# A new order of gates, scale tile, values and token split in the experts part of a fused attention, mixer and experts kernel

**Profile.** The page is one execution under the profiler, slowest core; times in us unless marked ns, Lnnn a source line. Parts: engine busy times, 40 slices in busy tenths (PEclk is TensorE's granted clock), DMA queues, the critical chain, the costliest instruction groups (busy, mean ns, idle before and its releaser), DMA issues.

```text
span 767.7 us, 16141 instructions
## 1 busy us (share of the span) xinstructions
PE 713.8 (93%) x6764; PEld 651.4 (85%) x6764; DVE 329.6 (43%) x748; ACT 247.9 (32%) x728; POOL 177.7 (23%) x212
## 2 busy tenths in 40 slices
PE   6889999999999999999999999998888998798886
PEld 3667878889999999999999999997777888687765
DVE  4556574745270261302212223156535545553552
ACT  3445444543150211202102012053534444253351
POOL 5676564621030040000000004304111401411010
PEclk9889998999999999999999999999989999999999
DMA  7765353303030000000000000000000000010011
GB/s 224 208 190 178 119 167 101 103 22 111 1 137 1 1 1 1 1 1 1 0 1 1 1 1 28 1 1 1 1 1 14 29 21 2 27 35 1 15 49 62
DMA packets 34919, 35.66 MB, mean 46 GB/s; under 512 B 2656, under 2 KB 24352, under 8 KB 34848
## 3 DMA queue, kind: packets, MB, share of 16 engines
q1 hardware_dynamic: 34848, 34.64, 14.6%
HBM read 29.91 MB, written 4.72 MB: 45 GB/s over the span
## 4 chain that ended last, share of the span: by engine, by line
PE 82%; DVE 7%; issue 4%; ACT 3%; POOL 1%; DMA 1%; SPq 1%; DVEq 0%; ACTq 0%; POOLq 0%
PE psum L671 75%; PE psum L890 2%; PE psum L736 1%; PE psum L723 1%; DVE nmx L1360 1%; PE psum L916 1%; PE psum L771 1%; DVE scw L1395 1%; ACT pTh L951 1%; DVE pTl L1158 1%; PE psum L731 1%; DMA v_rows<-v 1%; ACT p_e L1096 1%; DVE outs L1426 0%; DVE xl L1158 0%
## 5 line engine op out<-in xcount | busy, mean ns | idle before, releaser
L1044 ACT ACTIVATE hh<-psum 128x384 fp32r<-128x384 f32 x72 | 35.4, 492 | 235.3 <-PE psum L671 235.2
L671 PE MATMUL psum<-uch,wc1h 128*128 128x384 f32 x288 | 96.8, 336 | 0.0
L671 PE MATMUL psum<-ucl,wc1h 128*128 128x384 f32 x288 | 96.3, 334 | 0.0
L671 PE MATMUL psum<-uch,wc1l 128*128 128x384 f32 x288 | 96.2, 334 | 0.0
L671 PE MATMUL psum<-hh,wc2h 128*128 128x384 f32 x288 | 96.2, 334 | 0.0
L671 PE MATMUL psum<-hl,wc2h 128*128 128x384 f32 x288 | 96.2, 334 | 0.0
L671 PE MATMUL psum<-hh,wc2l 128*128 128x384 f32 x288 | 96.2, 334 | 0.0
L1242 DVE SCALAR_TENSOR_TENSOR hl<-psum,hh 128x384 fp32r<-128x384 f32 x72 | 40.1, 557 | 110.1 <-ACT hh L1044 110.1
L1277 DVE TENSOR_TENSOR U<-psum,U 128x384 f32<-128x384 f32 x24 | 13.4, 557 | 107.9 <-PE psum L671 107.9
L1096 ACT ACTIVATE p_e<-psum,nmx 128x128 f32<-128x128 f32 (+4 forms) x72 | 39.2, 548 | 48.4 <-DVE nmx L1360 48.4
L671 PEld LDWEIGHTS psum<-uch,wc1h 128*128 128x128 f32 x288 | 54.1, 188 | 0.3
(11 more groups left out here) (180 smaller groups left out, 1651.0 us busy)
## 6 DMA issues: line engine op xcount, KB each, us to landing
v_win<-v SPq DMA_DIRECT2D x64, 80.0 KB
k_in<-kT SPq DMA_DIRECT2D x16, 291.0 KB, 4.5
q_in<-qT SPq DMA_DIRECT2D x16, 288.0 KB, 3.5
v_rows<-v SPq DMA_DIRECT2D x32, 144.0 KB
out<-outs SPq DMA_DIRECT2D x16, 256.0 KB, 2.0
wc1l_raw<-w_ch SPq DMA_DIRECT2D x12, 256.0 KB, 3.9
wc2l_raw<-w_ch SPq DMA_DIRECT2D x12, 256.0 KB, 3.8
wpl_raw<-w_proj SPq DMA_DIRECT2D x4, 386.0 KB, 5.9
```

Source lines behind the costliest of these rows:

```text
L671: return pe.matmul(o, lhsT, rhs, start=first, stop=last, skip_group_check=True)
L1044: act.activation(hh[:, m, :], psum[:, bank["ch1", z, m], 0:CHUNK], ACT.Relu).then_inc(hh_done, 1)
```

**Starting point.**

| what | us or share |
|---|---|
| median time (two runs, 761.74 to 770.1) | 765.92 us |
| profiled execution, its own time | 769.48 us |
| span in the trace | 767.7 us |
| TensorE matmul busy | 713.8 us (93%) |
| VectorE busy | 329.6 us (43%) |
| ScalarE busy | 247.9 us (32%) |
| GpSimd busy | 177.7 us (23%) |
| mean granted TensorE clock | 0.964 |

**Computes.**

```python
def _moe2_ref(x, w_gate, wq, wk, wv, wo):          # x: 4 x 576 x 512, 4 experts, head size 64
    logits = x @ w_gate
    topk = np.argpartition(-logits, K, axis=-1)[..., :K]        # K = 2
    ...
    w = np.exp(sel)
    w /= w.sum(-1, keepdims=True) + 1e-09
    for e in range(E):
        q = x @ wq[e]
        k = x @ wk[e]
        v = x @ wv[e]
        scores = scale * (q @ k.transpose(0, 2, 1))
        ...                                        # causal mask, exp, sum
        a /= a.sum(-1, keepdims=True) + 1e-09
        ye = a @ v @ wo[e]
        for kk in range(K):
            mask = topk[:, :, kk] == e
            out += mask[..., None] * w[:, :, kk:kk + 1] * ye
```

**Change tried.** The gates' `compare` moves behind the turning of the last row tile of an even pair. In a pair's first row tile, `choose`, `weigh` and `scales` come ahead of the values, and the token split `split_x` comes behind `take_values`. `normalize` moves behind the turning of the second row tile. The first dense block after the values starts at bank 4, and the last one before the values always takes bank 5.

```diff
--- before.py
+++ after.py
@@ -49,6 +49,7 @@
 NTOK = ST + KT
 NWC1 = MT * 3
 
+DENSE = ("proj_qk", "proj_v", "proj_out")
 T0, T1, O0, O1, TOKB = 2, 3, 5, 6, (4, 7)
 PA, PB = 4, 5
 TURN = (6, 7)
@@ -203,24 +204,27 @@
             elif n < end:
                 steps.append(("expert_scores", n + 1, 0))
             steps += fill[i][0:1]
+            if i == 0 and n:
+                if odd:
+                    steps += [("choose", b), ("weigh", b)]
+                steps.append(("scales", n - 1, 0, ST))
+                steps += [("expert_values", n - 1, z, e) for z in range(2) for e in range(2)]
+                steps.append(("take_values", n - 1))
             if i == 0:
                 steps += x
-                if n:
-                    steps += [(g, b - 1 + odd) for g in ("choose", "weigh") if odd]
-                    steps += [("expert_values", n - 1, z, e) for z in range(2) for e in range(2)]
-                    steps.append(("take_values", n - 1))
             if i == 1 and n:
-                steps += [("scales", n - 1, 0, ST)]
-                steps += [("turn_scales", n - 1, z) for z in range(2)] + [("normalize", n - 1)]
+                steps += [("turn_scales", n - 1, z) for z in range(2)]
             steps += fill[i][1:]
             if n == end and i == 2:
                 steps.append(("scales", n, 0, 2))
             if n == end and i == 3:
                 steps += [("turn_scales", n, 0)] + [("expert_values", n, 0, e) for e in range(2)]
                 steps.append(("normalize_end", 0))
+            steps.append(("turn_p", n, i))
+            if i == 1 and n:
+                steps.append(("normalize", n - 1))
             if not odd and i == ST - 1:
                 steps.append(("compare", b))
-            steps.append(("turn_p", n, i))
     steps += [("scales", end, 2, ST), ("proj_out", B - 1, 0), ("proj_out", B - 1, 1)]
     steps += [("turn_scales", end, 1)] + [("expert_values", end, 1, e) for e in range(2)]
     steps.append(("normalize_end", 1))
@@ -280,7 +284,7 @@
             while mixing and turn in TOKB:
                 turn = (turn + 1) % 8
             take(step, turn)
-    for step in experts:
+    for at, step in enumerate(experts):
         kind = step[0]
         if kind == "expert_scores":
             _, n, i = step
@@ -292,9 +296,13 @@
                     take(("tile", tile_at(n, i, e)), t + e)
         elif kind == "expert_values" and step[3] == 0:
             take(("AB"[step[2]], step[1]), (PA, PB)[step[2]])
+            dense = 0
         elif kind == "proj_out" and step[1] == B - 1:
             take(step, step[2] % 4)
-        elif kind in ("proj_qk", "proj_v", "proj_out"):
+        elif kind in DENSE:
+            later = (x[0] for x in experts[at + 1:] if x[0] in DENSE or x[0] == "expert_values")
+            if next(later, None) == "expert_values":
+                dense = 1
             take(step, (PA, PB)[dense])
             dense ^= 1
         elif kind == "turn_p":
```

**After the run.** The kernel now needs 3.6% less time.

The changed kernel takes 739.76 us in the median of 11 runs (733.35 to 745.66), the kernel before 767.5 us in the runs beside it. The ratio is 0.9638, with a 95% interval of 0.9595 to 0.968.

What follows compares the result with a forecast made beforehand. TensorE was taken as the busy engine of the experts part, losing time to waits behind VectorE. 9.9 + 13 + 6 - 3 = 26 us less than 765.9 gave about 740 us, between 730 and 752.

Steps and rivals of the forecast that it cites:

- The wait for the output block's copy goes, 9.9 us: Experts part, ahead of the values: TensorE's three 3.3 us waits for bank 4 to drain all go, 9.9 us.
- The wait for the scale tile goes, 13 of 14.6 us: Experts part: scale tile made before VectorE waits for the values, so 13 of 14.6 us in seven TensorE waits go.
- The token split behind the values costs 3 us, 1 us in each of three batches: After the values: VectorE's copies (1.55 us) delay the turned tile, GpSimd's pieces land about when wanted; 3 us lost allowed.
- The clock gives back 6 us: Experts part: TensorE's clock drops after some six long waits go; up to 9.6 us may return, 6 counted.
- The strongest way to a slower kernel: VectorE stands in the ranking's chain before taking the values; TensorE waits 4 us for seven pairs, 28 us; about 768 us or more.

**Why the prediction was right, and which term was off.**

The forecast was 740 us, in a range of 730 to 752, and the kernel took 739.76 us. The main cause is the one it was built on: TensorE stood still behind VectorE's list at two places, for the bank of an output block and for the scale tile (gate over softmax sum), and its waits in the experts part fell from 32.7 to 15.4 us. With them went most drops of its clock, and the part became 27.3 us shorter.

- **The wait for the output block's copy goes, 9.9 us.** Right. Three waits of 3.3 us stood ahead of the values, and none is in the changed kernel. With the gates' ranking moved alone each fell to 1.4 us and the kernel took 758.71 us, beside 766.96 us before; with the bank rule added they were gone, at 754.6 us, though 2.9 us of them came back ahead of the scale tile, which was still late there. The new order of scale tile, split and `normalize` alone, without either, kept all 9.9 us and took 760.79 us.
- **The wait for the scale tile goes, 13 of 14.6 us.** Right as a mechanism: the three waits of 3.07 us in even pairs are gone, and none is left for the tile itself. But in three odd pairs the same turning then waited for the turned tile (the low part of the transposed exponentials), which holds the bank that the turning wants.
- **The token split behind the values costs 3 us, 1 us in each of three batches.** In the split VectorE casts the next batch's tokens to their high part and GpSimd subtracts it to get the low part. This is the term that was mis-sized. The prediction named the delay of the next turned tile but took no wait from it, and weighed the cost at the first projection, where no wait for the split's pieces shows. (It also counted 1.2 us of wait between the values and that projection in the kernel before, where the trace has 0.99 us; the sum does not use it.) The cost came earlier, ahead of the scale tile's turning: 2.13, 2.13 and 3.54 us, 7.8 us in all. The prediction counted 1.55 us for VectorE's four casts; behind the values they took 3.99 us, because GpSimd's subtractions ran between them. With GpSimd held back until the casts were done they took 1.56 us, the waits of 2.13 us went, that of 3.54 us fell to 1.13 us, and the kernel took 729.69 us, a ratio of 0.95 to the kernel before, against 0.9638 for the changed kernel. Waits saved net are 32.7 - 15.4 = 17.3 us; the sum had 9.9 + 13 - 3 = 19.9 us.
- **The clock gives back 6 us.** The right direction, and too low. The experts part is 27.3 us shorter, and 17.3 us of it are waits, so about 10 us come from matmuls that run faster: busy matmul time in it fell from 214.50 to 204.73 us for the same 1481 records, and the mean granted clock rose from 0.94 to 0.97. Behind the 3.3 us wait it had been 0.55 for 3.5 us; the same values now run at 1.00. Behind a wait of 2.13 us that is left, it is still 0.56 for the 3 us of 588 to 591 us, and in the kernel with GpSimd held back it is 0.97 or more in every such stretch of the part. The Trainium skill, "TensorE: Matmul & The Clock Gate", Part 1, says that the clock gate is set by how busy the PE array has been recently; these rows agree. The length of a wait alone does not tell what follows: with the ranking and the banks moved alone, a wait of 1.58 us was followed by a clock of 0.53 from 603 to 606 us, and its twin of 1.57 us a batch later by full clock.
- **The strongest way to a slower kernel**, VectorE standing in the ranking's chain before it can take the values, did not come: in the changed kernel that chain, scale tile included, is through at 580.5 us, while the values still run until 582.2 us. It needs GpSimd free. With the token split put back ahead of the gates, GpSimd gave the gates only after 5.5 us of splitting, TensorE waited 3.1 us for the values' bank in two pairs and 5.0 us for the turned tile in the first, and the kernel took 749.69 us.

The two errors, 2.6 us too much from the waits and 4 us too little from the clock, nearly cancel, and that the forecast lies within 1 us of the median is luck; the point is closer than its terms. In the profiled execution 6.4 us more were gained ahead of the experts part, where nothing was changed; that is scatter, as the same part took between 267.2 and 277.1 us in the seven traces, and it is why its 734.0 us lie further from before than the medians do. The new place of `normalize` was never run by itself, so its share is not shown.

**What to carry to other kernels.**

Where every engine walks one list, look at what stands between a bank's last read and the engine that has to do it: small work on VectorE with answers from ScalarE and GpSimd held a bank for 3.3 us, and moving it by one step was worth 1.2% of the kernel alone. Count behind each wait the drop of TensorE's clock as well; here it brought about 10 us beside 17.3 us of waits. When a pair of jobs on VectorE and GpSimd is moved, do not carry their durations over: see whether they now alternate, and let the one that TensorE waits for finish first; holding GpSimd back until the casts were done was worth another 1.4% here.

**What the runs showed of the hardware that was not expected.**

Casts on VectorE and subtractions on GpSimd shut each other out, and who goes first changed with the steps around them. In the kernel before, the four casts ran one behind the other in 1.55 us, and GpSimd's first subtraction, started among them, is recorded with 2.31 us in place of 1.4. In the changed kernel, with the same start of GpSimd 0.52 us after the first cast, GpSimd came in after the second cast, and the third and fourth took 1.69 and 1.65 us. With GpSimd made to wait for all four casts, all twelve of the kernel took 0.449 to 0.454 us. The rows of the changed kernel:

```profile
583.12 1.58 POOL L1452 TENSOR_TENSOR ul<-U,uh 128x576 fp32r<-128x576 f32 x1 [3.70 <-DVE uh L1304]
583.33 1.69 DVE L1304 CAST uh<-U 128x576 fp32r<-128x576 f32 x1
```

The Trainium skill, "SBUF — State Buffer", section "SBUF: two separate sides", has it that the port pair which VectorE (in a 2-port mode, or with two SBUF inputs) and GpSimd share is an exclusive lock, held for a whole instruction, and that the loser fully blocks. The rows agree: the third cast ends at 585.02 us, 0.32 us after GpSimd's first piece, which ended at 583.12 + 1.58 = 584.70 us. Why GpSimd wins in one order and not in the other stays open.

Small operations can pay the same price. In the kernel before, beside the split:

```profile
594.80 1.14 DVE L1339 SCALAR_TENSOR_TENSOR gw<-rank,gw 128x20 f32<-128x20 f32 x1
595.97 0.18 DVE L1343 TENSOR_REDUCE gmax<-gw 128x5 f32<-128x20 f32 x1
596.18 1.12 DVE L1347 TENSOR_SCALAR gmax<-gmax 128x5 f32<-128x5 f32 x1
597.33 0.19 DVE L1349 RECIPROCAL gmax<-gmax 128x5 f32<-128x5 f32 x1
```

The masking of the gates' 20 columns and the adding of a constant to five sums took 1.14 and 1.12 us, and each ended 0.03 us after a piece of GpSimd's; in the changed kernel, away from the split, they took 0.18 and 0.17 us. Not every operation pays: the reduction and the reciprocal between them took 0.18 and 0.19 us, 0.17 and 0.19 us away from the split, and the turned tile's subtraction, which reads PSUM, took 0.28 us while GpSimd was splitting.
